# An eighth place for the x operands, taken in turn by the blocks

### What is the reference?

```python
q_c, k_c, v_c = chunks of 64 positions of q, k, v     # 8 batches, 8 heads, 576 positions, head size 64
scores = (1 / 8) * q_c @ k_c.T
attn = softmax(scores)
x = heads of attn @ v_c, side by side                 # 4608 x 512
h = ((x @ w1) * (x @ w2)) @ w3                        # w1, w2: 512 x 1024, w3: 1024 x 1024
x2 = h @ w_out                                        # 1024 x 512
h2 = x2 @ w_in                                        # 512 x 2048
g = max(h2, 0) + alpha * min(h2, 0)
return g @ w_out2                                     # 2048 x 512
```

### What was edited?

There are eight places instead of seven. Each full block leaves one of them free, and the operands of the next block take the places in turn: B11 the free one, T1 the old place of B11, T2 its own, B21 that of T1, T3 that of B21, B22 that of T3, T4 that of B22; the place of T4 becomes the free one. The half block's operands lie two in a place. The waits of `x_hi` name the product that frees the place. On ScalarE and VectorE the HI and LO of B11 move from step 6 to step 2 (3 ahead of the half block), those of T1 from step 7 to step 6 (4), and the LO of T2, T3, B22 and T4 change their place in the order of step 7 and step 0. Attention, combinations and matmuls are the same in number and size.

```diff
@@ -111,8 +111,22 @@
 
         wab_even = [at(f"wab_even{i}", 14 * i, [2, OPS, 2, P], F32R) for i in range(4)]
         wab_ring = [at(f"wab_ring{i}", 56 + 14 * i, [2, OPS, 2, P], F32R) for i in range(2)]
-        xop = [at(f"xop{j}", 84 + 8 * j, [2, 2, TOK], F32R) for j in range(OPS)]
-        xop_half = [at(f"xop_half{j}", 84 + 4 * j, [2, 2, HALF], F32R) for j in range(OPS)]
+        xop_at = [84 + 8 * i for i in range(7)] + [152]
+        xop_place = [at(f"xop{i}", xop_at[i], [2, 2, TOK], F32R) for i in range(OPS + 1)]
+        places = [{B11: 0, T2: 1, T1: 2, B21: 7, T3: 3, B22: 4, T4: 5}]
+        free_place = [6]
+        for _ in range(LAST - 1):
+            old = places[-1]
+            places.append({B11: free_place[-1], T1: old[B11], T2: old[T2], B21: old[T1], T3: old[B21], B22: old[T3],
+                           T4: old[B22]})
+            free_place.append(old[T4])
+
+        half_place = {B11: free_place[-1], T1: free_place[-1], T2: places[-1][B11], B21: places[-1][B11],
+                      T3: places[-1][T2], B22: places[-1][T2], T4: places[-1][T1]}
+        xop_half = [at(f"xop_half{j}", xop_at[half_place[j]] + (4 if j in (T1, B21, B22) else 0), [2, 2, HALF], F32R)
+                    for j in range(OPS)]
         qk = [at(f"qk{i}", 140 + 4 * i, [2, TOK]) for i in range(2)]
         vh = [at(f"vh{i}", 148 + 2 * i, [TOK]) for i in range(2)]
         soft = [at(f"soft{i}", 160 + 2 * i, [CH, D]) for i in range(2)]
@@ -133,7 +147,7 @@
 
 
         w3o = [at(f"w3o{f}", 140 + 4 * f, [2, TOK], F32R) for f in range(FA)]
-        w3o_raw = [at(f"w3o_raw{f}", 114 + 2 * f, [TOK]) for f in range(FA)]
+        w3o_raw = [at(f"w3o_raw{f}", xop_at[places[-1][T3 if f < 4 else B22]] + 2 * (f % 4), [TOK]) for f in range(FA)]
         ab_raw = [at(f"ab_raw{i}", 130 + 2 * i, [TOK]) for i in range(AB_RAW)]
         ab_hl = [at(f"ab_hl{i}", 172 + 4 * i, [2, TOK], F32R) for i in range(AB_HL)]
         y_out = [at(f"y_out{i}", 114 + 8 * i, [NY, TOK]) for i in range(2)]
@@ -297,10 +311,13 @@
             return [xr[0][:, :, 0:HALF], xr[0][:, :, HALF:], xr[2][:, :, 0:HALF], xr[2][:, :, HALF:],
                     xt2[:, :, 0:HALF]]
 
+        def x_place(b, j):
+            return xop_place[places[b][j]] if b < LAST else xop_half[j]
+
         def x_operand(b, j):
             b11, b12, b21, b22, t2 = x_blocks(b)
             src = {B11: b11, T2: t2, T1: b12, B21: b21, T3: b11, B22: b22, T4: b21}[j]
-            return (xop if b < LAST else xop_half)[j], src
+            return x_place(b, j), src
 
         def operand(n, j):
             if n < LAST:
@@ -395,6 +412,7 @@
 
                 if n == 0:
                     sp.wait_ge(prod_done[6], A_STEPS)
+                    sp.wait_ge(w3o_lo_ready, FA)
                 else:
                     sp.wait_ge(yop_lo[T4], n)
                     sp.wait_ge(t2_made, n)
@@ -753,7 +771,7 @@
             def a_product(s, j):
                 n, f = divmod(s, FA)
                 b = BANKS_A[s % 2][(0, 1, 2, 0, 1, 2, 1)[j]]
-                op = xop if n < LAST else xop_half
+                op = x_place(n, j)
                 if f == 0:
                     pe.wait_ge(xop_lo[j], n + 1)
                 if j == 0:
@@ -780,7 +798,7 @@
                     pe.wait_ge(c22_ready, s + 1)
                 for k in range(2):
                     mm = product(bank[b][:, 0:width(n)], lambda e: wab_op(f)[:, e, W_OF[j], k, :],
-                                 lambda e: op[j][:, e, k, :], k == 0 and j not in (3, 6), k == 1, onto=j in (3, 6))
+                                 lambda e: op[:, e, k, :], k == 0 and j not in (3, 6), k == 1, onto=j in (3, 6))
                 mm.then_inc(prod_done[j], 1)
 
             for j in range(3):
@@ -948,14 +966,25 @@
 
             def x_hi(b, j):
                 dst, src = x_operand(b, j)
-                if b:
-                    act.wait_ge(prod_done[j], FA * b)
+
+                if b == LAST:
+                    if j in (B11, T1):
+                        act.wait_ge(prod_done[T4], FA * (LAST - 1))
+                    else:
+                        act.wait_ge(prod_done[{T2: B11, B21: B11, T3: T2, B22: T2, T4: T1}[j]], FA * LAST)
                 elif j == B11:
-                    act.wait_ge(w3o_stored[0], 64)
-                elif j < B22:
-                    act.wait_ge(w3t_used, (0, 10, 12, 14, 16)[j])
-                else:
+                    if b == 0:
+                        act.wait_ge(w3o_stored[0], 64)
+                    elif b == 1:
+                        act.wait_ge(w_lo_ready, 2 * FA)
+                    else:
+                        act.wait_ge(prod_done[T4], FA * (b - 1))
+                elif b:
+                    act.wait_ge(prod_done[{T1: B11, T2: T2, B21: T1, T3: B21, B22: T3, T4: B22}[j]], FA * b)
+                elif j == T4:
                     act.wait_ge(w_lo_ready, 2 * FA)
+                elif j != B21:
+                    act.wait_ge(w3t_used, {T2: 10, T1: 12, T3: 14, B22: 16}[j])
                 if j == B11:
                     act.wait_ge(x_ready, 2 * (4 * b + 1))
                 if j == B21:
@@ -1085,16 +1114,17 @@
                     if attend_in(s) is not None:
                         for i in range(2):
                             copy_probs(2 * attend_in(s) + i)
-                if n < LAST and f == FA - 2:
+                if n < LAST and f == (2 if n < LAST - 1 else 3):
                     x_hi(n + 1, B11)
+                if n < LAST and f == (6 if n < LAST - 1 else 4):
+                    x_hi(n + 1, T1)
                 if attend_in(s) is not None:
                     for i in range(2):
                         keep_x(2 * attend_in(s) + i)
                 if n < LAST and f == FA - 2:
                     x_hi(n + 1, T2)
-                    x_hi(n + 1, T1)
+                    x_hi(n + 1, B21)
                 if n < LAST and f == FA - 1:
-                    x_hi(n + 1, B21)
                     x_hi(n + 1, T3)
                     x_hi(n + 1, B22)
                 if s in (1, 2, 3, 4):
@@ -1123,6 +1153,7 @@
                     act.wait_ge(prod_done[j], A_STEPS + STEPS * n)
                 else:
                     act.wait_ge(prod_done[6], A_STEPS)
+                    act.wait_ge(w3o_lo_ready, FA)
                 if j in (B11, B21):
                     act.wait_ge(yb_loaded[0 if j == B11 else 2], 16 * (n + 1))
                 if j == B22:
@@ -1404,20 +1435,21 @@
                 n, f = divmod(s, FA)
                 follows = s + 1 < A_STEPS
                 couple = softmax_in(s)
-                if n and f == 0:
-                    x_lo(n, T4)
-                if n < LAST and f == FA - 1:
-                    x_lo(n + 1, T2)
                 if s in (2, 4):
                     wab_split_lo(s + 2)
                 if couple is not None:
-                    for i in range(2):
-                        shift(2 * couple + i)
+                    shift(2 * couple)
+                if n < LAST and f == FA - 1:
+                    x_lo(n + 1, T2)
+                if couple is not None:
+                    shift(2 * couple + 1)
                 if s in (3, 5):
                     wab_split_lo(s + 2)
                 a_c22(s)
-                if n < LAST and f == FA - 1:
-                    x_lo(n + 1, T1)
+                if n and f == 0:
+                    x_lo(n, T4)
+                if n < LAST and f == (2 if n < LAST - 1 else 3):
+                    x_lo(n + 1, B11)
                 if couple is not None:
                     invert(2 * couple)
                 a_c12(s)
@@ -1425,19 +1457,21 @@
                     x_lo(n + 1, B21)
                 if couple is not None:
                     invert(2 * couple + 1)
+                if n < LAST and f == (6 if n < LAST - 1 else 4):
+                    x_lo(n + 1, T1)
                 if follows:
                     a_u2(s + 1)
+                if n < LAST and f == FA - 1:
+                    x_lo(n + 1, T3)
                 a_c21(s)
                 ab1(s)
                 if follows:
                     a_v(s + 1)
                 if n < LAST and f == (5 if n < LAST - 1 else 1):
                     x_t1(n + 1)
-                if n < LAST and f == FA - 2:
-                    x_lo(n + 1, B11)
+                if n < LAST and f == (6 if n < LAST - 1 else 3):
                     x_t2(n + 1)
                 if n < LAST and f == FA - 1:
-                    x_lo(n + 1, T3)
                     x_lo(n + 1, B22)
                 if n == LAST and 3 <= f < 7:
                     w3o_lo(2 * f - 6)

```

### What did one profiled run look like?

The page is one execution under the profiler, slowest core; times in us unless marked ns, Lnnn a source line. Parts: engine busy times, 40 slices in busy tenths (PEclk is TensorE's granted clock), DMA queues, the critical chain, the costliest instruction groups (busy, mean ns, idle before and its releaser), DMA issues.

```text
span 1459.0 us, 21400 instructions
## 1 busy us (share of the span) xinstructions
PE 1404.6 (96%) x8592; PEld 1163.6 (80%) x8592; DVE 796.1 (55%) x1124; ACT 432.2 (30%) x711; POOL 262.7 (18%) x208
## 2 busy tenths in 40 slices
PE   7889989899899999999999999999899999999998
PEld 5668768688688888888887888888788888888887
DVE  5776775755845622444236353535296565565560
ACT  4654332332311233444223131312032222222221
POOL 2233321312212100143452111100700000000000
PEclk9999999999999999999999999999999999999999
DMA  7565645546444755454343424233743333333430
GB/s 274 189 218 195 246 167 196 194 154 215 143 153 161 237 167 175 167 194 143 127 142 149 166 109 164 107 135 135 240 159 130 130 120 102 126 124 121 130 102 29
DMA packets 96419, 231.05 MB, mean 158 GB/s; under 512 B 9920, under 2 KB 16064, under 8 KB 92608
## 3 DMA queue, kind: packets, MB, share of 16 engines
q1 hardware_dynamic: 87536, 181.45, 37.0%
q10 hardware_dynamic: 8784, 48.24, 9.4%
HBM read 144.71 MB, written 84.93 MB: 157 GB/s over the span
## 4 chain that ended last, share of the span: by engine, by line
PE 82%; DVE 4%; DMA 3%; issue 2%; ACT 1%; POOL 1%; SPq 0%; ACTq 0%; DVEq 0%; POOLq 0%
PE bank L684 27%; PE bank L688 27%; PE bank L685 27%; DVE xop L1251 2%; DMA ab_dram<-ga_w 1%; PE bank L727 1%; DMA g_half<-gt 1%; PE bank L702 1%; PE bank L713 1%; DMA yb<-y_dram 0%; DVE ga_u L1383 0%; DVE row_max L1266 0%; DVE row_sum L1275 0%; DVE ga_w L1373 0%; DVE gt L1472 0%
## 5 line engine op out<-in xcount | busy, mean ns | idle before, releaser
L1472 DVE TENSOR_TENSOR gt<-bank,gt 128x512 f32<-128x512 f32 (+1 forms) x200 | 124.9, 636 | 204.1 <-PE bank L688 164.0
L684 PE MATMUL bank<-wo,g_hl 128*128 128x512 f32 x576 | 224.1, 389 | 0.0
L685 PE MATMUL bank<-wo,g_hl 128*128 128x512 f32 x576 | 224.1, 389 | 0.0
L688 PE MATMUL bank<-wo,g_hl 128*128 128x512 f32 x576 | 224.1, 389 | 0.0
L684 PE MATMUL bank<-yop,wop 128*128 128x512 f32 x448 | 174.4, 389 | 1.4 <-DVE gt L1472 1.4
L685 PE MATMUL bank<-yop,wop 128*128 128x512 f32 x448 | 174.3, 389 | 0.0
L688 PE MATMUL bank<-yop,wop 128*128 128x512 f32 x448 | 174.3, 389 | 0.0
L1251 DVE TENSOR_TENSOR g_hl<-g_raw,g_hl 128x1024 fp32r<-128x1024 f32 x72 | 88.2, 1225 | 135.6 <-ACT g_hl L1193 135.6
L1193 ACT CAST g_hl<-g_raw 128x1024 fp32r<-128x1024 f32 x72 | 75.5, 1049 | 267.0 <-PE bank L688 245.8
L684 PEld LDWEIGHTS bank<-wo,g_hl 128*128 128x128 f32 x576 | 108.1, 188 | 22.6
L688 PEld LDWEIGHTS bank<-wo,g_hl 128*128 128x128 f32 x576 | 108.1, 188 | 22.4
(11 more groups left out here) (144 smaller groups left out, 2427.5 us busy)
## 6 DMA issues: line engine op xcount, KB each, us to landing
g_dram<-gt SPq DMA_DIRECT2D x128, 256.0 KB, 2.4
g_raw<-g_dram SPq DMA_DIRECT2D x64, 512.0 KB, 4.1
wab_ring<-wab_dram ACTq DMA_DIRECT2D x16, 1792.0 KB, 8.7
qk<-qkv SPq DMA_DIRECT2D x36, 512.0 KB, 5.4
ab_raw<-ab_dram SPq DMA_DIRECT2D x72, 256.0 KB, 2.8
vh<-qkv SPq DMA_DIRECT2D x36, 256.0 KB, 4.0
y_dram<-y_out ACTq DMA_DIRECT2D x9, 1024.0 KB, 4.0
yb<-y_dram SPq DMA_DIRECT2D x18, 512.0 KB, 6.0
```

The source lines that it names most:

```text
L684: nc.tensor.matmul(dst, stat(HI), mov(HI), start=first, stop=False, skip_group_check=onto)
L685: nc.tensor.matmul(dst, stat(LO), mov(HI), start=False, stop=False, skip_group_check=onto)
L688: return nc.tensor.matmul(dst, stat(HI), mov(LO), start=False, stop=last, skip_group_check=onto)
L1472: return nc.vector.tensor_tensor(tile(n, i, dst), bank[BANKS_XYZ[i % 2][k]][:, 0:width(n)], tile(n, i, src), ALU.add)
```

### What were the times without the change?

| | before |
|---|---|
| median of 3 runs | 1460.36 us (1460.10 to 1461.86) |
| profiled execution | 1460.8 us, span 1459.0 us |
| TensorE matmuls busy | 1404.6 us (96%) |
| VectorE busy | 796.1 us (55%) |
| ScalarE busy | 432.2 us (30%) |
| GpSimd busy | 262.7 us (18%) |
| granted TensorE clock, mean | 0.994 |
| share of the last chain that lies on TensorE, on VectorE | 82%, 4% |

### Did it help?

The edit hardly moved the run time (-0.36%).

The changed kernel takes 1456.51 us (median of 8 runs, 1452.99 to 1459.32), the kernel before 1462.57 us in 8 runs of its own. The ratio is 0.9964 with a 95% interval of 0.9953 to 0.9975: faster by about 5.3 us (0.0036 x 1462.6). The direction was right and the median lies in the range, at its upper edge; of the 8.9 us forecast, counted from the 1460.36 us of the first three runs, 60% came; counted from 1462.57 us the forecast time is 11.1 us lower, and a little under half of that came. The ratios here are estimates with their intervals; the plain medians give 6.1 us. The profiled execution took 1456.42 us, with a span of 1454.6 us beside 1459.0 us before.

What follows compares the result with a forecast made beforehand. TensorE was taken to bound the x stage except at block hand-overs, where VectorE sets the pace; 3.0 us at each of three full hand-overs, nothing at the last, gave 1460.4 - 9.0 = 1451.4 us; predicted 1451.5, range 1447.5 to 1457.0 us.

Steps and rivals of the forecast that it cites:

- The bottleneck: First hand-over, 180 to 195 us: VectorE, busy 14.7 of 15 us, sets the pace while TensorE works 9.5.
- The sum forecast for a hand-over: Each full hand-over: VectorE's backlog shrinks 3.6 of 5.5 us by B11, T1 and the gap before T2; 3.0 us counted.
- T3 ahead of two others, which may save a little more: Hand-over: T3's subtraction placed ahead of two combinations may save a little more; no size given.
- the gain should reach the end: After the hand-overs: TensorE bounds what follows, so the 9.0 us gain lasts, 1460.4 to 1451.4 us.
- The other side that was named: Every block: reordered subtractions and extra ScalarE copies delay combinations or head copies, net loss about 1.2 us each; 1464 us.

### Why was the prediction right in direction and too large?

The forecast was 1451.5 us, 8.9 us faster; the kernel took 1456.5 us, faster by a ratio of 0.9964 to the kernel before, 5.3 us. It became faster because two of VectorE's LO subtractions (what the rounding of an operand left), those of the operands B11 and T1, left the stretch at each hand-over from one block of the x stage to the next, in which VectorE works without a gap and TensorE waits for it. It gained less than it could because a third subtraction, that of operand T3, was put ahead of the product a*b that TensorE needs next: that joined the waits into one of 3.06 us, behind which TensorE's granted clock fell in two of three cases. With T3's subtraction alone put back behind a*b, the kernel took 1449.6 us, a ratio of 0.9914.

- The bottleneck was read rightly. Before, VectorE was busy 14.7 of 15 us at a hand-over and TensorE idle for 5.5 of them. After, the waits are 3.1 us at each of the three full hand-overs, and between them nothing is gained.
- The moves carry the gain. With the eight places and these two moves alone, all else in VectorE's old order, the kernel takes 1454.3 us, a ratio of 0.9934 (0.9919 to 0.9949), 9.7 us faster than before, with the clock unchanged at 0.9935. With the new order alone on seven places the ratio is 1.0005. Undoing B11's move in the changed kernel brings the ratio from 0.9964 to 0.9974, undoing T1's to 0.9988.
- The sum forecast for a hand-over was 1.2 us (B11) + 1.2 (T1) + 1.2 (VectorE's gap ahead of T2's subtraction), 3.6 of 5.5 us, of which 3.0 were counted. Its size was right. B11's move measured 1.1 us where the clock stayed up, T1's 1.0 us of wait (without it the clock fell at every hand-over, so what it is worth apart from the clock is not shown), and the places of T2 and T4 together 1.3 us. With T3's subtraction put back behind a*b, each of the three hand-overs gains 3.6 us (interval of that kernel's ratio 0.9897 to 0.9931).
- The step that failed is "T3 ahead of two others, which may save a little more", and with it that the clock was given no term. Putting T3 ahead costs 0.0050 by the ratios, 7.3 us. T3's 1.7 us run ahead of a*b, for which TensorE's next product waits, while T3's own reader comes later in TensorE's order. The wait that this makes is hardly longer in sum than without it (3.07 against 2.65 us), but it is one piece of 3.1 us instead of 1.4 + 1.2. In the profiled run the three hand-overs gained 0.5, 3.3 and 1.9 us: the clock fell behind the first (to 0.57 over 5 us) and the third, not behind the second. Without the falls the three would have gained 10.0 us, a little more than the 9.0 forecast; the falls took 4.3 us of it. Over the timed runs the clock's median is 0.990 for the changed kernel and 0.993 before. As an estimate, 0.003 of 1455 us is 4.4 us, and with the 5.3 us measured that makes 9.7 us, close to the 8.9 forecast.
- That "the gain should reach the end" because TensorE bounds what follows held less well. In the half block 1.8 of 7.0 us were given back. VectorE waited there 9.4 us for stores that had to leave its buffers (7.7 us before), so the pace of that stretch is not TensorE's alone. At its step 1 the changed kernel was still 7.2 us ahead; it lost 1.1 us at step 3 and 0.8 us at step 5, where VectorE waits for a store. The loss goes with that wait: in eight profiles the three with the longest (8.9 to 9.4 us) lost 1.8 to 3.1 us, the others, at 6.3 to 8.3 us, lost at most 0.2 or gained, one with T3 ahead among them by 1.3 us. What made the stores late stays open.
- The other side that was named, extra ScalarE copies in steps 2 and 6 delaying combinations in every block, did not come: the steps between the hand-overs take the same time to 0.02 us. What worked against the change was the length of one wait, which the forecast did not consider.

### What carries over to other kernels?

When a helper engine falls behind for a short stretch, take out of that stretch the work that is free to go earlier, and spend a spare buffer on just that; then order what is left by the sequence in which the bound engine asks for it. Look at the longest single wait as well as at the sum of the waits: here the kernel with 3.5 us in four pieces at each hand-over took 1454.3 us, and the one with 3.1 us in one piece 1456.5 us.

### What did the runs show of the hardware?

- The falls of the clock went with the length of the longest single wait, not with the sum. Of 15 full hand-overs in five profiles whose longest TensorE wait was 3.1 us, 11 show a granted clock below 1.00 behind it; of nine in three profiles whose longest was 1.4 to 1.6 us, none does, though the sum was up to 5.6 us. A fall took away 1.5 to 2.8 us. It is not a matter of the hand-overs: behind the 2.9 us waits near 51 and 88 us, which all eight profiles have, the clock fell in 12 of 16 cases, so that the kernel before, too, has a mean clock of 0.994 and not of 1. The same wait in the same program did or did not bring it on, which gives these kernels a spread of their own (the changed kernel took 1453 to 1459 us at clocks of 0.991 to 0.987). The Trainium skill (TensorE: Matmul & The Clock Gate, Part 1: The HAM clock gate) names two levels, 1.2 and 2.4 GHz, and a monitor that runs on its own, so that it meets a kernel at different phases. The traces agree on the lower level: behind the first hand-over of the changed kernel the granted clock is 0.50 of the full one over 190 to 194 us. That the same wait fell or did not fits the second, but no run here shows the monitor.
- A wait costs more than its idle time. At the second hand-over the waits fell by 2.5 us and the gain was 3.34 us with no change of clock. Around the wait of 1.59 us that ends at 281.13 us in the kernel before, the last matmul started 1.99 us earlier, 0.17 us more than the wait and one step of 0.23 us, and the next one starts 0.33 us after instead of 0.23. That is 0.27 us for a restart, and one is left of four: 0.8 us, the difference. At the full clock the first matmul after such a wait takes 0.47 to 0.51 us, where the clock has fallen 0.77 us.
- VectorE's LO subtraction of a full operand takes 1.22 us, but 1.5 to 2.6 us where it meets a GpSimd instruction. In the changed kernel the one at 188.49 us took 2.62 us while this GpSimd instruction ran:

```profile
187.67 2.37 POOL L596 TENSOR_TENSOR xr<-xr,xt 128x1024 f32<-128x1024 f32 x1
```

  It ends at 190.04 us; 1.55 us from the subtraction's start to there, and 1.22 us of its own, make 2.77 us. The Trainium skill (SBUF — State Buffer, Who interferes with whom) says that a VectorE instruction with two SBUF inputs and a GpSimd instruction that reads SBUF exclude each other; this row agrees within 0.2 us. So the place of a subtraction also sets its price: T1's, moved to step 6, took 2.13 us at 168.34 us, beside a GpSimd instruction that ended at 169.39 us, where in the kernel before it had taken 1.22 us in step 7.
